# A chunked scan ahead of two MLP stages: one load issued earlier, nine cleared tiles on another engine, one chunk's decay scans moved behind a solver

## The chip, the cores and the metric

The kernel runs on one core of a Trainium2 chip. The metric is the device time of one execution in microseconds (us), lower is better. The engines are named as in the profile: PE (TensorE), DVE (VectorE), ACT (ScalarE), POOL (GpSimd) and SP (SyncE, which here only issues transfers).

## The reference, cut to what matters

```python
def _attn_ref(r, k, v, w, a, b):              # each (4, 8, 768, 40): 32 heads, 768 steps
    state = np.zeros((B, H, D, D))
    for t in range(S):
        y[:, :, t] = np.einsum('bhd,bhde->bhe', rt, state)
        Sa = np.einsum('bhde,bhe->bhd', state, at)
        state_decay = state * wt[:, :, None, :] - np.einsum('bhd,bhe->bhde', Sa, bt)
        state = state_decay + np.einsum('bhd,bhe->bhde', vt, kt)

def reference(...):
    x = _attn_ref(...)                        # as 3072 rows of 320
    x = _moe_ref(x, ...)                      # rms norm, gated MLP, 320 -> 1536 -> 320
    return _moe2_ref(x, ...)                  # 8 experts, 320 -> 1024 -> 320, Sinkhorn weights
```

The change touches the first stage alone, a linear recurrence over 768 steps in each of 32 heads.

## The kernel before, in words

**The scan.** The 768 steps are cut into `NC` = 12 chunks of `C` = 64. Inside a chunk the recurrence becomes small matrix products. For chunk n:

- DVE builds the decays from `w`: two scans along 1040 columns, `decay_after(n)` (L1055, tile `q_ex`) and `decay_before(n)` (L1072, tile `p_ex`), and with them the scaled `a_t` (L1082, `scale_a`) and `x_bk` (L1090, `scale_x`, two halves).
- PE makes the lower triangular matrices (`make_lm`, `pair<-a_t,x_bk`), DVE masks them into `lm` (L1094, `mask_lm`).
- The 16 x 16 diagonal blocks of these matrices are inverted on POOL, step after step (`solve`, L727 to L740, tiles `l_in`, `tt`, `tt_tmp`, `zz`). To bring them into its layout SP writes them to memory with eight transfers (`put_l`, L446, to `l_scratch`) and reads them back (`get_l`, L455, to `l_in`). The result goes out (`put_tz`, L464, `t_scratch` and `z_scratch`) and comes back as `t_m` (`get_t`, L475, six transfers), `z_d` (`get_zd`, L484, four) and `z_f` (`get_zf`, L493, four).
- PE completes the inverse: `make_m` (`pair<-t_m,lm`), `add_mv` (`pair<-uv_s,lm`, needs `v`), `make_t32` (`pair<-m_s,z_d`, needs `z_d`), `make_z32` (`pair<-z_d,m_s`), `make_m2`, `add_g` and `make_z12`, with DVE and ACT copying between them (`copy_m2`, L878, tile `m_s`).
- PE then makes U, its product into the state, its transposes (L1628), the product with `r` (`make_ruv`, `pair<-r_t,uv_t`, needs `r`), the output (`make_y`, `pair<-ruv,bk_s`, and `add_gr`, `pair<-r_t,g_n`).

**The order.** It is written out by hand. Every engine has one loop over i from -3 or -2 to 11. In iteration i the engines work on chunk i's output part, on chunk i+1's completion of the inverse (`make_m` to `make_z12`), on chunk i+2's matrices and solver, and on chunk i+3's decays. An engine runs its instructions in order, and a wait holds all that is queued behind it. Semaphores tie the engines together.

**SP's order** in iteration i: `put_y(i-1)`, `put_tz(i+1)`, loads of `a` and of `b`, `k` (`load_a`, `load_x`, L426 and L435), `put_l(i+2)`, `get_t(i+1)`, `get_l(i+2)`, `get_zd(i+1)`, `get_zf(i+1)`, `load_w(i+4)` (L422), two `load_check`s (L413), a piece of the MLP's weights. So the solver of a chunk starts only when SP has issued `put_l` and `get_t` and `get_l`, and the next `put_l` follows the solver's end by `put_tz` and the loads.

**ACT's order** in iteration i: `copy_u(i)`, then `load_r(i)` (L905, two transfers, waits for `pe_y` of chunk i-1), `copy_ut` twice (L858), `copy_bk` twice (L866), `copy_gn`, `load_v(i+1)` (L898), `copy_m2(i+1)`, `copy_w(i+1)`, `copy_z12(i+1)`. The tile `r_t` has one buffer, so its load has to wait until `add_gr` of the chunk before has read it.

**The checks.** `check(n)`, n = 0 to 15, on DVE (L1048) takes the extremes of a sixteenth of `w`, for a branch to a slow path that ordinary data don't take. Two of them stand at the end of DVE's iterations -3 to 4.

**The start.** POOL clears 14 tiles with memsets, builds three masks, and counts in `pool_set`. Nine of the memsets (L690: `g_t`, `uv_s`, `t_m`, `z_d`, `m_s`, two `z_f`, `w_s`, `g_n`) stand last. DVE first clears two tiles, then waits for the masks (`NSET_EYE`), copies them (L1200, L1203) and starts the first decay scan.

**After the scan** two MLP stages run for most of the time, block by block, on weights that POOL splits into high and low parts.

Of the kernel before, what the change touches and what calls it, by code (L numbers as in the profile page):

```python
# [5 lines left out]
F32 = mybir.dt.float32  # L6
# [7 lines left out]
P = 128  # L14
# [8 lines left out]
def build_program(nc, r, k, v, w, a, b, r_T, k_T, v_T, w_T, a_T, b_T, v_S, moe_w_gate, moe_w_val,  # L23
# [42 lines left out]
    NCHK = 16  # L66
# [122 lines left out]
    w_any = cc("w_any", [P, 1], F32)  # L189
    chh = Carve(h_off, h_end)  # L190
# [58 lines left out]
    with ctx:  # L249
# [18 lines left out]
        pool_set = sem("pool_set")  # L268
        q_ready = sem("q_ready")
# [99 lines left out]
        NSET_DVE, NSET_RAW, NSET_EYE, NSET_POOL = 4, 2, 9, 18  # L369
# [33 lines left out]
        def _(sp):  # L403
# [160 lines left out]
            go()  # L564
            for i in range(-3, NC):
                if valid(i - 1):
                    put_y(i - 1)
                if valid(i + 1):
                    put_tz(i + 1)
                if i > -3 and valid(i + 3):  # L570
                    load_a(i + 3)
                    load_x(i + 3)
                if valid(i + 2):
                    put_l(i + 2)
                if valid(i + 1):
                    get_t(i + 1)
# [10 lines left out]
                if i > -3 and 2 * (i + 3) + 1 < NCHK:  # L587
                    load_check(2 * (i + 3))
                    load_check(2 * (i + 3) + 1)
# [83 lines left out]
        def _(pool):  # L673
            pool.memset(x_raw[:, :, :, :, :], 0.0).then_inc(pool_set, 1)
# [13 lines left out]
            for t in (g_t[:, :], uv_s[:, :, :, :], t_m[:, :, :, :], z_d[:, :, :, :], m_s[:, :, :, :], z_f[0][:, :, :, :],  # L688
                      z_f[1][:, :, :, :], w_s[:, :], g_n[0][:, :, :, :]):
                pool.memset(t, 0.0).then_inc(pool_set, 1)  # L690
# [143 lines left out]
        def _(act):  # L834
# [89 lines left out]

            act.wait_ge(pool_set, NSET_POOL)
            for i in range(-2, NC):
                if valid(i):
                    copy_u(i)
                    load_r(i)
                    copy_ut(i, 0)  # L930
                    copy_ut(i, 1)
# [5 lines left out]
                if valid(i + 1):  # L937
                    load_v(i + 1)
                    copy_m2(i + 1)
                    copy_w(i + 1)  # L940
                    copy_z12(i + 1)
# [90 lines left out]
        def _(dve):  # L1032
# [175 lines left out]
            for i in range(-3, NC):  # L1208
                if i == -2:
                    dve.wait_ge(pool_set, NSET_POOL)  # L1210
                if valid(i + 2):
# [18 lines left out]
                if i == NC - 1:  # L1230
                    dve.wait_ge(yc_stored[0], 64 * (NC // 2))
                    dve.sem_inc(chunk_seen, 1)
                    front_lo(0)
                if valid(i + 3):
# [16 lines left out]
                if 2 * (i + 3) + 1 < NCHK:  # L1251
                    check(2 * (i + 3))
                    check(2 * (i + 3) + 1)
                if i == 5:
# [245 lines left out]
        def _(pe):  # L1500
# [239 lines left out]
            go()  # L1740
            for i in range(-2, NC):
# [258 lines left out]
```

## Time and profile before

| | |
|---|---|
| median of 3 runs | 2314.11 us (2302.54 to 2321.43) |
| the profiled execution's own time | 2304.08 us |
| its span in the trace | 2302.4 us |
| PE busy | 2180.1 us, 95% of the span |
| DVE, ACT, POOL busy | 746.8, 446.7, 522.5 us |
| first PE instruction of the scan | 22.8 us after the span's start |
| first PE instruction of the MLP stages | 499.1 us |
| mean granted TensorE clock | 0.986 of full |

The page gives averages over the span. The change lies in its first 500 us, where no engine is busy all the time; there the trace has to be read row by row: who waits, for whom, and what ends that wait.

### The profile page before, as it was taken

The numbers are of one execution on the slowest core, as the hardware profiler recorded it, in microseconds if no ns is written. First come the engines' busy times: TensorE is split into PE (matmuls) and PEld (weight loads), VectorE is DVE, ScalarE is ACT, GpSimd is POOL, SyncE is SP. The second block draws the span as 40 slices with busy tenths as digits, with TensorE's granted clock in tenths as the row PEclk, the third lists the DMA queues.
The fourth block names the chain that finished last, engine by engine and source line by source line (L and its number), as shares of the span: only waits on it lengthen the run. The fifth ranks groups of instructions, "written<-read, shape, count | busy, mean of one in ns | idle before, by whom it ended". The sixth has DMA issues, their size and how long they took to land.

```text
span 2302.4 us, 52551 instructions
## 1 busy us (share of the span) xinstructions
PE 2180.1 (95%) x22030; PEld 1975.1 (86%) x22030; DVE 746.8 (32%) x1172; ACT 446.7 (19%) x705; POOL 522.5 (23%) x695
## 2 busy tenths in 40 slices
PE   2788888889999999999999999999999999999999
PEld 1778888878888888999999999999999999999998
DVE  7456555232222221622222222222222222222222
ACT  0121212222222222111111111111111111111111
POOL 5456454244222225220300200300200300200000
PEclk9998999999999999999999999999999999999999
DMA  3555555331000001010100100100100100100000
GB/s 85 105 110 106 109 99 102 68 80 30 15 9 5 23 0 51 15 36 0 50 0 4 48 0 0 51 0 5 46 0 0 50 0 5 36 0 0 15 23 30
DMA packets 216079, 81.09 MB, mean 35 GB/s; under 512 B 180736, under 2 KB 200192, under 8 KB 215936
## 3 DMA queue, kind: packets, MB, share of 16 engines
q1 hardware_dynamic: 160016, 71.10, 12.9%
q10 hardware_dynamic: 55920, 7.87, 2.2%
q8 instruction: 117, 1.92, 0.4%
q14 instruction: 26, 0.21, 0.0%
HBM read 66.34 MB, written 12.58 MB: 34 GB/s over the span
## 4 chain that ended last, share of the span: by engine, by line
PE 91%; DMA 3%; issue 2%; POOL 1%; DVE 1%; SPq 1%; ACTq 0%; ACT 0%; DVEq 0%; POOLq 0%
PE pair L1823 42%; PE pair L1835 35%; PE pair L1510 13%; DMA r_t<-in_r_T_dram 2%; PE pair L1659 1%; DMA uv_s<-in_v_dram 0%; PE pair L1580 0%; PE pair L1628 0%; SPq L446 0%; ACTq L905 0%; POOL tt L737 0%; POOL tt_tmp L732 0%; PE pair L1812 0%; DVE mask L1200 0%; DMA stage<-in_moe_w_val_dram 0%
## 5 line engine op out<-in xcount | busy, mean ns | idle before, releaser
L1835 PE MATMUL pair<-e_dn,h_hi 128*128 128x320 f32 x3072 | 680.1, 308 | 0.0
L1823 PE MATMUL pair<-x_hi,e_up 128*128 (+1 forms) x1920 | 625.3, 391 | 0.0
L1378 DVE SCALAR_TENSOR_TENSOR h_lo<-pair,h_hi 128x512 fp32r<-128x512 f32 x384 | 265.5, 691 | 958.7 <-ACT h_hi L999 958.4
L1835 PEld LDWEIGHTS pair<-e_dn,h_hi 128*128 128x128 f32 x3072 | 529.1, 188 | 30.0 <-issue 0.5
L1835 PE MATMUL pair<-e_dn,h_lo 128*128 128x320 f32 x1536 | 474.6, 309 | 0.0
L1823 PE MATMUL pair<-x_lo,e_up 128*128 (+1 forms) x1152 | 453.6, 394 | 0.0
L999 ACT ACTIVATE h_hi<-pair 128x512 fp32r<-128x512 f32 x384 | 230.0, 599 | 1146.3 <-PE pair L1823 1146.3
L1823 PEld LDWEIGHTS pair<-x_hi,e_up 128*128 128x128 f32 x1920 | 360.6, 188 | 66.0
L1835 PEld LDWEIGHTS pair<-e_dn,h_lo 128*128 128x128 f32 x1536 | 288.3, 188 | 0.0
L1823 PEld LDWEIGHTS pair<-x_lo,e_up 128*128 128x128 f32 x1152 | 216.2, 188 | 33.5
L696 POOL CAST e_up<-stage 128x512 fp32r<-128x512 f32 x48 | 29.4, 613 | 837.0 <-PE pair L1835 811.4
L785 POOL TENSOR_TENSOR h_lo<-prod,h_hi 128x512 fp32r<-128x512 f32 x72 | 98.3, 1365 | 271.2 <-ACT h_hi L986 271.0
L1357 DVE TENSOR_TENSOR prod<-silu,pair 128x512 f32<-128x512 f32 x72 | 49.5, 688 | 260.3 <-PE pair L1823 260.3
L1835 PE MATMUL pair<-wo_dn,h_hi 128*128 128x320 f32 x576 | 127.6, 308 | 1.3 <-POOL h_lo L785 1.3
L1823 PE MATMUL pair<-x_hi,wg_up 128*128 (+1 forms) x360 | 119.2, 396 | 0.8 <-issue 0.8
L1823 PE MATMUL pair<-x_hi,wv_up 128*128 (+1 forms) x360 | 116.7, 389 | 0.0
L1835 PEld LDWEIGHTS pair<-wo_dn,h_hi 128*128 128x128 f32 x576 | 99.2, 188 | 7.3 <-POOL h_lo L785 1.7
L737 POOL TENSOR_TENSOR tt<-tt,tt_tmp 128x15 f32<-128x15 f32 (+4 forms) x180 | 92.7, 515 | 14.1
L1391 DVE SCALAR_TENSOR_TENSOR acc<-pair,gates,acc 128x320 f32 (+1 forms) x168 | 80.9, 545 | 36.8 <-PE pair L1835 36.8
L1835 PE MATMUL pair<-wo_dn,h_lo 128*128 128x320 f32 x288 | 89.0, 309 | 0.0
L1823 PE MATMUL pair<-x_lo,wg_up 128*128 (+1 forms) x216 | 85.0, 393 | 0.0
L732 POOL TENSOR_TENSOR tt_tmp<-l_in,tt 128x15 f32<-128x15 f32 (+4 forms) x180 | 81.7, 454 | 14.1
(165 smaller groups left out, 2002.7 us busy)
## 6 DMA issues: line engine op xcount, KB each, us to landing
stage<-in_moe_w_dram SPq DMA_DIRECT2D x96, 128.0 KB, 2.7
stage<-in_moe_w_dram SPq DMA_DIRECT2D x64, 160.0 KB, 3.0
w_ext<-in_w_T_dram SPq DMA_DIRECT2D x48, 80.0 KB
x_raw<-in_b_T_dram SPq DMA_DIRECT2D x24, 160.0 KB
x_raw<-in_k_T_dram SPq DMA_DIRECT2D x24, 160.0 KB
a_raw<-in_a_T_dram SPq DMA_DIRECT2D x24, 160.0 KB
w_chk<-in_w_dram SPq DMA_DIRECT2D x16, 240.0 KB, 4.0
uv_s<-in_v_dram ACTq DMA_DIRECT2D x24, 160.0 KB, 3.8
```

What stands on the lines that cost most here:

```text
L696: pool.tensor_copy(hi, src).then_inc(split_step, 1)
L732: pool.tensor_tensor(tt_tmp[:, 0:rest, 0:cols], l_now[:, s, s + 1:BLK].unsqueeze(2).broadcast_to([P, rest, cols]), tt[:, s, 0:cols].unsque ...
L737: pool.tensor_tensor(tt[:, s + 1:BLK, 0:cols], tt[:, s + 1:BLK, 0:cols], tt_tmp[:, 0:rest, 0:cols], ALU.subtract).then_inc(solve_step, 1)
L785: pool.tensor_tensor(h_lo[:, i % 2, :], prod[:, i % 2, :], h_hi[:, i % 2, :].bitcast(F32), ALU.subtract).then_inc(lo_done, 1)
L999: act.activation(h_hi[:, fc % 2, :], h_bank[fc % 4][:, :], ACT.Relu).then_inc(relu_done, 1)
L1357: dve.tensor_tensor(prod[:, i % 2, :], silu[:, i % 2, :], h_bank[2 * par + 1][:, :], ALU.mult).then_inc(pair_free, 1)
L1378: dve.scalar_tensor_tensor(out=h_lo[:, fc % 2, :], in0=h_bank[fc % 4][:, :], scalar=0.0, in1=h_hi[:, fc % 2, :].bitcast(F32), op0=ALU.max, ...
L1391: dve.scalar_tensor_tensor(out=dst, in0=acc_bank[j][:, 0:DM], scalar=gate, in1=dst, op0=ALU.mult, op1=ALU.add).then_inc(acc_added, 1)
L1510: return pe.matmul(dst, lhs, rhs, start=start, stop=stop, skip_group_check=True)
L1659: last = pe.transpose(p_w[0:LANES, 2 * C * j:2 * C * j + LANES], two(g_t, 0, j), ident[0:LANES, 0:LANES])
L1823: last = pe.matmul(bank[:, :], weights[:, wt, cols], x[:, xt, at], start=(i == 0), stop=(i == len(parts) - 1))
L1835: last = pe.matmul(acc_bank[j][:, 0:DM], h[:, fc % 2, cols], weights[:, part, fc, :], start=(fc == 0 and i == 0), stop=(fc == chunks - 1 a ...
```

## The change

- **r behind V.** ACT issues `load_r(i + 1)` in iteration i, right behind `load_v(i + 1)`, in place of `load_r(i)` behind `copy_u(i)`. It still waits for `pe_y`.
- **Nine tiles cleared by ACT.** POOL's nine memsets go. POOL first clears one column, `zero_col`, and ACT copies it, broadcast, over the nine tiles. Their count is a new semaphore, `act_set`, for which SP waits ahead of its loop, PE ahead of its first matmul, DVE in iteration -2, and ACT ahead of its loop. `pool_set` now counts to 9.
- **The first T ahead of L.** In iteration -1 SP issues `get_t(0)` right behind `put_tz(0)`, ahead of the loads and of `put_l(1)`. The other chunks' `get_t` stay where they were.
- **The third chunk's scans behind the first solver.** In iteration -1 DVE waits for all of `solve(0)` ahead of `decay_after(2)`.
- **The checks.** Two checks still stand at the end of DVE's iteration -3, none in -2, and the rest in -1 to 5. The evaluation of all moves from iteration 5 to 6.

```diff
@@ SP @@
             sp.wait_ge(pool_set, NSET_POOL)
             go()
+            sp.wait_ge(act_set, NSET_ACT)
+            go()
             for i in range(-3, NC):
...
+                if i == -1:
+                    get_t(0)
                 if i > -3 and valid(i + 3):
                     load_a(i + 3)
                     load_x(i + 3)
                 if valid(i + 2):
                     put_l(i + 2)
-                if valid(i + 1):
+                if i >= 0 and valid(i + 1):
                     get_t(i + 1)
...
-                if i > -3 and 2 * (i + 3) + 1 < NCHK:
-                    load_check(2 * (i + 3))
-                    load_check(2 * (i + 3) + 1)
+                if i > -2 and 2 * (i + 2) + 1 < NCHK:
+                    load_check(2 * (i + 2))
+                    load_check(2 * (i + 2) + 1)
@@ POOL @@
+            pool.memset(zero_col[:, :], 0.0).then_inc(zero_set, 1)
...
-            for t in (g_t[:, :], uv_s[:, :, :, :], t_m[:, :, :, :], z_d[:, :, :, :], m_s[:, :, :, :], z_f[0][:, :, :, :],
-                      z_f[1][:, :, :, :], w_s[:, :], g_n[0][:, :, :, :]):
-                pool.memset(t, 0.0).then_inc(pool_set, 1)
@@ ACT @@
+            act.wait_ge(zero_set, 1)
+            for t in (g_t[:, :], uv_s[:, :, :, :].rearrange("p r h x -> p (r h x)"),
...
+                rows, cols = t.shape
+                act.activation(t, zero_col[0:rows, :].broadcast_to([rows, cols]), ACT.Copy).then_inc(act_set, 1)
+            act.wait_ge(act_set, NSET_ACT)
             act.wait_ge(pool_set, NSET_POOL)
             for i in range(-2, NC):
                 if valid(i):
                     copy_u(i)
-                    load_r(i)
                     copy_ut(i, 0)
...
                     load_v(i + 1)
+                    load_r(i + 1)
                     copy_m2(i + 1)
@@ DVE @@
+                    dve.wait_ge(act_set, NSET_ACT)
...
+                if i == -1:
+                    dve.wait_ge(solve_step, SOLVE)
+                    dve.sem_inc(chunk_seen, 1)
                 if valid(i + 3):
                     decay_after(i + 3)
...
-                if 2 * (i + 3) + 1 < NCHK:
-                    check(2 * (i + 3))
-                    check(2 * (i + 3) + 1)
-                if i == 5:
+                if i == -3 or i > -2 and 2 * (i + 2) + 1 < NCHK:
+                    check(2 * max(i + 2, 0))
+                    check(2 * max(i + 2, 0) + 1)
+                if i == 6:
@@ PE @@
+            go()
+            pe.wait_ge(act_set, NSET_ACT)
```

ACT's queue before, in iteration 1 (from `copy_u(1)`); `uv_s<-pair` is U, `uv_s<-in_v_dram` the load of V, `m_s<-pair` is `copy_m2(2)`:

```order
L851 ACTIVATE uv_s<-pair 64x16x40 [waits pe_ut,pe_ds,pe_u]
L851 ACTIVATE uv_s<-pair 64x16x40
L905 DMA r_t<-in_r_T_dram 40x32x32 [waits pe_y]
L905 DMA r_t<-in_r_T_dram 40x32x32
L858 ACTIVATE uv_t<-pair 104x2x512 [waits pe_ruv,pe_ut] x2
L866 ACTIVATE bk_s_105<-pair 128x2x320 [waits pe_y,pe_bk] x2
L872 ACTIVATE g_n_119<-pair 104x8x2x40 [waits pe_y,pe_st]
L898 DMA uv_s<-in_v_dram 64x16x40 [waits pe_ds,pe_ut]
L898 DMA uv_s<-in_v_dram 64x16x40
L878 ACTIVATE m_s<-pair 128x512 [waits pe_z12,pe_m2]
```

and the same place now:

```order
L856 ACTIVATE uv_s<-pair 64x16x40 [waits pe_ut,pe_ds,pe_u]
L856 ACTIVATE uv_s<-pair 64x16x40
L863 ACTIVATE uv_t<-pair 104x2x512 [waits pe_ruv,pe_ut] x2
L871 ACTIVATE bk_s_105<-pair 128x2x320 [waits pe_y,pe_bk] x2
L877 ACTIVATE g_n_119<-pair 104x8x2x40 [waits pe_y,pe_st]
L903 DMA uv_s<-in_v_dram 64x16x40 [waits pe_ds,pe_ut]
L903 DMA uv_s<-in_v_dram 64x16x40
L910 DMA r_t<-in_r_T_dram 40x32x32 [waits pe_y]
L910 DMA r_t<-in_r_T_dram 40x32x32
L883 ACTIVATE m_s<-pair 128x512 [waits pe_z12,pe_m2]
```

The two loads of r have moved from ahead of the copies of the transposes to between V and `copy_m2`.

SP's queue before, in iteration -1 from `put_tz(0)` on; `lm_111` and `l_in_128` belong to chunk 1, `t_m`, `z_d`, `z_f` to chunk 0:

```order
L464 DMA t_scratch<-tt 128x256 [waits solve_step]
L464 DMA z_scratch<-zz 128x256
L426 DMA a_raw<-in_a_T_dram 40x2x512 [waits a_ready]
L426 DMA a_raw<-in_a_T_dram 40x2x512
L435 DMA x_raw<-in_b_T_dram 40x2x512 [waits x_ready]
L435 DMA x_raw<-in_k_T_dram 40x2x512 x2
L435 DMA x_raw<-in_b_T_dram 40x2x512
L446 DMA l_scratch<-lm_111 16x16x16 [waits lm_masked]
L446 DMA l_scratch<-lm_111 16x16x16 x7
L475 DMA t_m<-t_scratch 16x16x16 [waits tz_out0]
L475 DMA t_m<-t_scratch 16x16x16 x5
L455 DMA l_in_128<-l_scratch 128x256 [waits l_out1]
```

and now:

```order
L467 DMA t_scratch<-tt 128x256 [waits solve_step]
L467 DMA z_scratch<-zz 128x256
L478 DMA t_m<-t_scratch 16x16x16 [waits tz_out0]
L478 DMA t_m<-t_scratch 16x16x16 x5
L429 DMA a_raw<-in_a_T_dram 40x2x512 [waits a_ready]
L429 DMA a_raw<-in_a_T_dram 40x2x512
L438 DMA x_raw<-in_b_T_dram 40x2x512 [waits x_ready]
L438 DMA x_raw<-in_k_T_dram 40x2x512 x2
L438 DMA x_raw<-in_b_T_dram 40x2x512
L449 DMA l_scratch<-lm_111 16x16x16 [waits lm_masked]
L449 DMA l_scratch<-lm_111 16x16x16 x7
L458 DMA l_in_128<-l_scratch 128x256 [waits l_out1]
```

The six reads of T moved ahead of 14 other transfers; `get_l` now follows `put_l` directly, and `get_zd` still stands behind both.

DVE's queue before, between the masks of chunk 1 (`lm_111`) and `mask_m(0)`; `whole_124` and `p_ex_96` belong to chunk 2:

```order
L1094 TENSOR_TENSOR lm_111<-pair,mask 128x2x512 [waits pe_lm] x2
L1055 SCALAR_TENSOR_TENSOR q_ex<-w_ext_102,resets 104x1040 [waits x_ready,in_w]
L1061 TENSOR_TENSOR whole_124<-w_ext_102,q_ex 104x16 [waits q_ready]
L1065 RECIPROCAL resets<-whole_124 104x16 [waits p_ready,whole_ready]
L1072 SCALAR_TENSOR_TENSOR p_ex_96<-w_ext_102,resets 104x1040 [waits reset_ready]
L1125 TENSOR_TENSOR m_s<-pair,mask_121 128x32x16 [waits pe_m]
```

and now:

```order
L1109 TENSOR_TENSOR lm_111<-pair,mask 128x2x512 [waits pe_lm] x2
L1070 SCALAR_TENSOR_TENSOR q_ex<-w_ext_102,resets 104x1040 [waits solve_step,x_ready,in_w]
L1076 TENSOR_TENSOR whole_124<-w_ext_102,q_ex 104x16 [waits q_ready]
L1080 RECIPROCAL resets<-whole_124 104x16 [waits p_ready,whole_ready]
L1087 SCALAR_TENSOR_TENSOR p_ex_96<-w_ext_102,resets 104x1040 [waits reset_ready]
L1140 TENSOR_TENSOR m_s<-pair,mask_121 128x32x16 [waits pe_m]
```

The order is the same; the first scan has a third wait, `solve_step`.

## Rows read from the trace of the kernel before

**Rows 1.** Stretches: start:end length, busy per engine, PEclk, DMA share, GB/s.

```profile
196.00:234.00 38.00, 32.38 (x1032) 30.43 (x1022) 20.67 (x27) 7.83 (x12) 20.98 (x34) 0.91 0.57 111
272.00:306.00 34.00, 29.32 (x998) 27.53 (x1000) 19.60 (x23) 7.17 (x10) 17.06 (x34) 1.00 0.55 101
500.00:2302.00 1802.00, 1795.25 (x9889) 1613.22 (x9888) 486.05 (x857) 347.99 (x570) 286.01 (x259) 1.00 0.06 19
```

**Rows 2.** Timeline of the start: start, us, engine, line, op, out<-in [idle <-releaser].

```profile
5.82 6.87 DVE L1200 COPY mask<-both_masks 64x64 f32<-64x64 f32 x1 [2.34 <-POOL minus_half L687]
...
10.81 1.84 POOL L690 MEMSET z_f<- 128x1024 f32 x2
...
12.77 0.56 DVE L1200 COPY mask<-both_masks 64x64 f32<-64x64 f32 x1
...
13.91 2.32 DVE L1055 TENSOR_TENSOR_SCAN q_ex<-w_ext,resets 104x1040 f32<-104x1040 f32 x1
```

**Rows 3.** Stretches of the start, while `w`'s short packets end.

```profile
7.00:8.00 1.00, 0.00 (x0) 0.00 (x0) 1.00 (x3) 0.00 (x0) 1.00 (x1) 1.00 0.74 104
8.00:9.00 1.00, 0.00 (x0) 0.00 (x0) 1.00 (x3) 0.00 (x0) 1.00 (x2) 1.00 0.62 200
```

**Rows 4.** Timeline: a scan beside the first solver.

```profile
40.30 0.27 POOL L737 TENSOR_TENSOR tt<-tt,tt_tmp 128x39 f32<-128x39 f32 x1
...
48.82 2.34 DVE L1055 TENSOR_TENSOR_SCAN q_ex<-w_ext,resets 104x1040 f32<-104x1040 f32 x1
...
49.07 2.16 POOL L737 TENSOR_TENSOR tt<-tt,tt_tmp 128x39 f32<-128x39 f32 x1
```

**Rows 5.** Timeline behind the first solver, a table load before it, and landings of L446.

```profile
31.05 1.28 ACT L866 ACT_TABLE_LOAD   x1 [31.05 <-PE pair L1580]
...
55.56 0.64 SPq L464 DMA_DIRECT2D z_scratch<-zz  x1
...
63.88 2.78 SPq L475 DMA_DIRECT2D t_m<-t_scratch  x6
...
67.29 1.83 SPq L484 DMA_DIRECT2D z_d<-z_scratch  x4
...
68.31 3.36 PE L1510 MATMUL pair<-t_m,lm 64*64 64x64 f32 x58 [16.22 <-DMA t_m<-t_scratch]
...
74.10 0.27 PE L1510 MATMUL pair<-m_s,z_d 64*64 64x64 f32 x2
...
DMA to landing us min/median/max: 2.5/3.6/4.0
```

**Rows 6.** PE's waits for r: two of them, and the tile's sum.

```profile
134.15 1.99 PE L1510 MATMUL pair<-r_t,uv_t 40*64 40x64 f32 x64 [4.48 <-issue]
...
208.79 1.16 PE L1510 MATMUL pair<-r_t,uv_t 40*64 40x64 f32 x64 [3.45 <-DMA r_t<-in_r_T_dram]
...
  PE pair L1510: 17.9, 7
```

**Rows 7.** Timeline: SP's `put_l` behind the loads (chunks 1, 9), one solver step.

```profile
124.13 0.63 SPq L435 DMA_DIRECT2D x_raw<-in_b_T_dram  x1
...
125.97 4.48 SPq L446 DMA_DIRECT2D l_scratch<-lm  x8
...
140.28 2.43 POOL L737 TENSOR_TENSOR tt<-tt,tt_tmp 128x55 f32<-128x55 f32 x1
...
412.88 1.27 SPq L464 DMA_DIRECT2D z_scratch<-zz  x1
421.39 4.01 SPq L446 DMA_DIRECT2D l_scratch<-lm  x8
```

**Rows 8.** Timeline, chunk 3: r's issue, `add_gr`, and `copy_m2`.

```profile
198.90 5.88 ACTq L905 DMA_DIRECT2D r_t<-in_r_T_dram  x2
...
219.31 1.03 PE L1510 MATMUL pair<-r_t,g_n 40*40 40x64 f32 x60
...
229.16 0.60 ACT L878 ACTIVATE m_s<-pair 128x512 f32<-128x512 f32 x1 [14.20 <-PE pair L1510]
```

More of the change, by code:

```diff
@@ L189, in build_program @@
     w_any = cc("w_any", [P, 1], F32)
+    zero_col = cc("zero_col", [P, 1], F32)
     chh = Carve(h_off, h_end)
@@ L268, in build_program @@
         pool_set = sem("pool_set")
+        zero_set = sem("zero_set")
+        act_set = sem("act_set")
         q_ready = sem("q_ready")
@@ L368, in build_program @@
         SOLVE = 2 * (BLK - 1) + 2
-        NSET_DVE, NSET_RAW, NSET_EYE, NSET_POOL = 4, 2, 9, 18
+        NSET_DVE, NSET_RAW, NSET_EYE, NSET_POOL, NSET_ACT = 4, 2, 9, 9, 9
         def schedule(tail, prep):
@@ L923, in front_hi @@
                 high_part(bass.ds(BT * blk, BT), xn_hi)
+            act.wait_ge(zero_set, 1)
+            for t in (g_t[:, :], uv_s[:, :, :, :].rearrange("p r h x -> p (r h x)"),
+                      t_m[:, :, :, :].rearrange("p h g s -> p (h g s)"), z_d[:, :, :, :].rearrange("p h g s -> p (h g s)"),
+                      m_s[:, :, :, :].rearrange("p h g s -> p (h g s)"),
+                      z_f[0][:, :, :, :].rearrange("p h g s -> p (h g s)"),
+                      z_f[1][:, :, :, :].rearrange("p h g s -> p (h g s)"), w_s[:, :],
+                      g_n[0][:, :, :, :].rearrange("p r j d -> p (r j d)")):
+                rows, cols = t.shape
+                act.activation(t, zero_col[0:rows, :].broadcast_to([rows, cols]), ACT.Copy).then_inc(act_set, 1)
+            act.wait_ge(act_set, NSET_ACT)
             act.wait_ge(pool_set, NSET_POOL)
```

## The prediction

> **What bounds the kernel now.** I read the stretches first [rows 1]. From 500 us on PE is busy 1795 of 1802 us at full clock: the MLP stages are PE's own work and the change does not touch them. So all it can move lies in the first 500 us, and what it saves there comes off the end. In a stretch of one chunk, 196 to 234 us, PE works 32.4 of 38.0 us and has a granted clock of 0.91; in 272 to 306 us it has 1.00. So in the scan PE is the engine in front, but it waits some 5 us a chunk. Next I read the timeline for what ends these waits. Third, the start: PE's first matmul comes at 22.8 us, and its first real run of work at 68.31 us, behind a wait of 16.22 us for T [rows 5].
>
> **The change, part by part.** The sum is made against the profiled execution, 2304.1 us.
>
> *Clearing on ACT.* DVE's copy of a mask, 64 columns, takes 6.87 us at 5.82, while POOL's memsets run one behind the other to 12.65; the same copy at 12.77 takes 0.56 [rows 2]. The nine memsets hold it. With them gone both copies and the reductions beside them are over at about 5.8 + 2 x 0.95 + 0.2 = 7.9 us (0.95 is the time from 12.77 to the last reduction's end, the 0.2 clears the ones). Then the scan waits for `w`. Its packets are the short ones at 104 GB/s; at 8 to 9 us the rate doubles to 200, as the next loads' longer packets follow [rows 3]. So `w` is there at about 8.3, and its semaphore somewhat later: the first scan starts at 9.0 in place of 13.91, **-4.9 us** (bounds: -5.9, if only the masks count, and -3.9). The nine copies have 9328 columns in all; ACT's copy of 512 takes 0.60 [rows 8], so 10.9 us at most, behind a table load of 1.28 [rows 5]: done by 13.2 us. Who waits for it: SP ahead of a load that waits for the first scans anyway (9.0 + 5.3 = 14.3), PE, whose first matmul comes at 17.9. Cost 0; if ACT needed twice as long, it would end near 24 and take back the gain and 6 us more. The table load leaves 31.05, where it lay beside DVE's scans: 0.
>
> *Scans behind the solver.* The third chunk's first scan starts at 48.82, and a solver step of 39 elements a partition, at 40.30 still 0.27 us long, takes 2.16 beside it [rows 4]; the second scan does the same to another step (2.13, some 1.9 too many). Both go: **-3.8 us** for the end of the first solver. What is late in exchange: two scans and two small steps, 5.3 us on DVE behind the solver's end, and behind them `mask_m(0)`, which waits for T, some 10 us away. Covered. The Trainium skill (SBUF — State Buffer, Who interferes with whom) says that a DVE instruction with two SBUF inputs and a GpSimd one that reads SBUF exclude each other for the whole instruction. By it each scan costs a step 2.3 minus what had been done, which the row at 49.07 bears out (2.16). The checks leave the first solver too; they slow its steps a little, which I take as 0.
>
> *T ahead of L.* Call the first solver's end S, some 0.5 us ahead of 55.56. Before: T's reads are issued at 63.88 for 2.78 us, PE starts 1.65 us after that, and reaches `make_t32` at 74.10 = S + 19.05 [rows 5]. Now SP first waits for T's write (about 1.9 us), issues the reads, and PE can start `make_m(0)` at S + 7. But `make_t32` needs `z_d`, which still stands behind the loads (2.4 us), `put_l` (4.5) and `get_l`. And `get_l` has lost its cover: T's six reads lay between `put_l`'s issue and its landing, 2.5 to 4.0 us. Worked out: T's issue ends at S + 5.4, the loads at S + 7.8, `put_l` runs from S + 8.4 to S + 12.9, its data have landed at S + 15.0, `z_d` is issued from S + 15.6 to S + 17.4 and is there at S + 19. So `make_t32` starts when it did. The price: the second solver starts 3.3 us later, less 1.7 for the DVE work that no longer lies beside it; its `put_l(2)` starts at S + 35.6, before at 89.66 = S + 34.6. **+1.0 us** (bounds -6, if `z_d` is no limit, and +4).
>
> *r behind V.* PE waits 3.45 us for r in chunk 3, 4.48 in chunk 1, and 17.9 us over seven chunks by the tile's row; three more that carry the label "issue" (4.48, 1.39, 1.18) end the same way: 24.9 us in all [rows 6]. With r issued about 20 us earlier these go. What is late next is the copy of the first transposes, which ACT ends about when PE ends its turns, so 0 to 0.3 us. **-24.9**. The load of V, issued just ahead, has 5 us to land where PE needs it and less when PE runs faster: **+3** (0 to +6).
>
> *Clock.* A granted clock of 0.91 over 38 us is 3.4 us of PE's pace. Eight of ten chunk stretches have 0.86 to 0.91, two have 1.00 [rows 1], 30 us in all. In the two with 1.00 the wait for r was among the shortest (1.8 and 1.4 us), in the next the clock fell at 1.2. So the wait is one cause, not the only one. I take half: **-15** (0 to -30).
>
> *The solver's chain.* `put_l` -> `get_l` -> solver -> `put_tz` -> loads -> `put_l` is a ring of its own. In chunk 1 the loads end at 124.76 and `put_l` starts at 125.97, of which 0.6 is SP's own pace: 0.6 us of slack. In chunk 9 it is 7 [rows 7]; over the nine chunks 0.6 to 7, 25 in all. So the chunks 1 to 4 (5.9 us together) could not lose 4 us each as they stand. But the ring gets shorter as well: in this kernel both scans fall into the solver, whose step at 140.28 takes 2.43 us for that [rows 7]; when PE comes to r's product 3 to 6 us sooner, the first scan falls ahead of it, 2 us less. That makes 14 us for these four against 15.8 wanted, and some friction: **+2.5**.
>
> *Sum.* -4.9 - 3.8 + 1.0 = -7.7 for the start; -24.9 + 3 - 15 + 2.5 = -34.4 for the chunks. -42.1 in all: 2262.0 against 2304.1. The median of the runs shown lies 10 us above the profiled one, so I put 4 on top: **2266 us**.
>
> **The rivals.**
>
> *The solver's ring becomes the bound and gets no shorter.* For it: 0.6 us of slack in chunk 1. Against it: the scans move. Each chunk then saves no more than its slack and no more than 3.9: 22.3, and 1.4 in the last chunk, with the start 31.4: 2277.
>
> *The clock stays where it is.* For it: it fell in one chunk with 1.2 us of wait. Against it: the two chunks at 1.00. 7.7 + 24.9 - 3 = 29.6: 2278.
>
> *The wait for r only changes its name,* to the transposes' copies or the solver. Against it: ACT's copies are over before r lands. Only the start stays, 7.7 us, and a few more: 2298.
>
> *Slower: r's issue holds ACT's queue.* It took 5.88 us in chunk 3, and now it stands ahead of `copy_m2`, between the end of `add_gr` (220.3) and 229.16 [rows 8]: 8.8 us of room. Above 8.8 each us of issue is a us of each of 11 chunks; slower than before from 8.8 + 42 / 11 = 12.6 us on, at 14 us 2321. For it: it now runs beside `w`'s load, of the same short packets. The Trainium skill (DMA: Bandwidth & Descriptors, Issuing engines are not separate DMA queues) says that transfers run on the same 16 engines whoever issues them, and interleave. By this rule r and `w` stretch each other; it sets no number for this case. Against it: twice the worst issue seen is 11.8.
>
> **How the numbers follow.** Forecast 0.62, the ring 0.17, the clock 0.12, the renamed wait 0.04, ACT's queue 0.03, others 0.02. The range: with the whole clock (another -12, as the ring allows) and an early T of some use 2246; with the clock's gain gone, V at +6 and an execution like the median 2290. What can be told from no change is about 1%, 23 us: 2291 and below is faster. Faster 0.88 (forecast, ring, clock, less 0.05 for their tails, and the others), within 1% 0.09, slower 0.03.
>
> **What would show it.** The first scan at 9 us, the first solver's end at 46 to 47. `make_m(0)` some 7 us behind it, then a gap ahead of `make_t32`, which comes 19 us behind it. PE's wait for r near 0, a wait for V of some tenths. Chunk stretches of 32 to 34 us in place of 34 to 38, clocks of 0.95 and more; solvers 2 us shorter. PE's MLP part as long as before, from 457 us on. Wrong it would be if PE's idle time ahead of `make_m` grew (the ring), if `copy_m2` started behind an r issue of over 8 us, or if the clock fell in as many chunks as now.

## The result, and the profile after

The changed kernel takes 2299.09 us (median of 20 executions, 2277.26 to 2317.14) against 2308.97 us for the kernel before beside it (20 executions, 2301.21 to 2321.43): a ratio of 0.993, with an interval of 0.991 to 0.995. A second set of the changed kernel gave 2299.29 us, 0.994 (0.991 to 0.997). The ratios are of means without the executions that lie over 1.5% above the kernel's fastest (one of these 20, four of the second set's 12, three of e1's 12 below); with them the quotients of the means are 0.994, 0.998 and 0.998. The kernel is faster by 10 us in the medians, where the forecast of 2266 had 43; the direction was right. Its profiled execution took 2279.70 us, near the fast end: executions of this kernel lie up to 50 us apart (2276.6 to 2327.6), with mean granted TensorE clocks from 0.991 down to 0.972, those of the kernel before 20 us apart.

The stretches, with the columns of [rows 1]. First one of the kernel before, from 80 us to near the scan's end:

```profile
80.00:475.00 395.00, 342.98 (x10983) 322.88 (x10985) 198.17 (x243) 84.58 (x119) 183.49 (x345) 0.92 0.50 97
```

and those of the changed kernel:

```profile
196.00:234.00 38.00, 31.99 (x1036) 30.26 (x1030) 22.62 (x30) 7.82 (x11) 17.01 (x34) 0.91 0.58 114
272.00:306.00 34.00, 31.67 (x1002) 29.84 (x997) 19.28 (x25) 7.82 (x11) 16.03 (x34) 0.90 0.56 107
80.00:475.00 395.00, 346.86 (x11287) 325.71 (x11283) 210.65 (x260) 92.28 (x126) 175.27 (x345) 0.95 0.53 102
475.00:2278.00 1803.00, 1796.18 (x9892) 1614.06 (x9892) 486.57 (x858) 348.06 (x570) 287.04 (x259) 1.00 0.06 19
```

The MLP part is as long as before (1803 us); it starts at 475.06 instead of 499.06. So the profiled execution's gain, 24 us, was made in the scan. The two short stretches have clocks of 0.91 and 0.90, where the kernel before had 0.91 and 1.00, but they are cut at fixed times and not at the same work. Over 80 to 475 us the clock rose from 0.92 to 0.95.

The start, timeline:

```profile
9.05 2.33 DVE L1070 TENSOR_TENSOR_SCAN q_ex<-w_ext,resets 104x1040 f32<-104x1040 f32 x1 [1.21 <-DMA w_ext<-in_w_T_dram]
...
45.81 0.35 SPq L467 DMA_DIRECT2D t_scratch<-tt  x1
45.89 2.33 DVE L1070 TENSOR_TENSOR_SCAN q_ex<-w_ext,resets 104x1040 f32<-104x1040 f32 x1 [4.97 <-POOL zz L745]
...
50.23 2.77 SPq L478 DMA_DIRECT2D t_m<-t_scratch  x6
...
54.69 3.36 PE L1529 MATMUL pair<-t_m,lm 64*64 64x64 f32 x58 [10.59 <-DMA t_m<-t_scratch]
...
66.73 3.38 PE L1529 MATMUL pair<-m_s,z_d 64*64 64x64 f32 x64 [6.18 <-issue]
...
83.69 4.53 SPq L449 DMA_DIRECT2D l_scratch<-lm  x8
```

Against [rows 2, 5]: the first scan starts at 9.05 (13.91 before), the first solver is over at 45.7, `make_m(0)` comes 13.6 us earlier (9.0 us behind the solver's end), then PE waits 6.18 us for `z_d`, and `make_t32(0)` comes 7.4 us earlier. `put_l(2)` starts at 83.69 instead of 89.66: 6.0 us of the start get through to there, behind the second solver.

Who waited for r and for T, 80 to 440 us. Each fence is the end of one tile's view: the idle time of the tile's own engine ahead of it by releaser, then the waiters. First r's tile in the kernel before, then T's tile there:

```profile
  issue: 33.9, 16
  DMA r_t<-in_r_T_dram: 16.5, 6
...
  DVE ruv L1094: 51.8, 20
  PE pair L1510: 16.5, 6
```

```profile
  PE pair L1510: 17.6, 9
  issue: 5.9, 15
...
DMA to landing us min/median/max: 1.7/2.0/3.4
```

and the same two after the change:

```profile
  issue: 15.4, 19
  ACT uv_t L863: 0.3, 1
...
  DVE ruv L1109: 30.8, 21
```

```profile
  PE pair L1529: 22.4, 10
  issue: 19.1, 12
  DMA t_m<-t_scratch: 12.8, 6
...
DMA to landing us min/median/max: 1.6/2.0/4.4
```

The DMA of r has gone from the list of what PE waits for, as meant. The DMA of T is new in it, 12.8 us in six chunks. Iteration 3, in which T is that of chunk 4 and L that of chunk 5, shows how it comes about (the other places that name a chunk go by the iteration too):

```profile
185.44 1.22 DVE L1109 TENSOR_TENSOR lm<-pair,mask 128x1024 f32<-128x1024 f32 x1 [2.53 <-PE pair L1529]
...
187.80 4.53 SPq L449 DMA_DIRECT2D l_scratch<-lm  x8
...
192.51 3.71 SPq L478 DMA_DIRECT2D t_m<-t_scratch  x6
194.82 1.35 ACTq L903 DMA_DIRECT2D uv_s<-in_v_dram  x2
...
200.27 3.54 PE L1529 MATMUL pair<-t_m,lm 64*64 64x64 f32 x61 [3.73 <-DMA t_m<-t_scratch]
```

SP sent T to DRAM at 183.44 us, nine us ahead of its reads, but it issues its reads behind `put_l` and its eight transfers, and `put_l` waits for the masks of L, which end at 186.66 (here for SP's loads as well, so that it starts 1.1 us behind them). PE, no longer held by r, comes 3.73 us too early, and then runs the 61 products in 3.54 us, at the lower of its two clocks: in steps of 2 us the granted clock is 1.00 up to 198 us, falls during this wait, and is 0.50 from 200 to 206. In the other nine of iterations 0 to 9 `put_l` starts within 0.2 us of the masks' end. It did so in all ten in the kernel before; there T's reads stood as far behind the masks, and the wait for r covered them. The ring that now shows is: masks, `put_l`, T's reads, `make_m` and what follows, `make_lm`, masks. It passes through SP's queue and not through the solver.

A count over the same work makes the balance plain. From the timelines: when `make_m(0)` starts, the sum of PE's gaps of over 0.15 us between there and the first MLP matmul, and what is left as work (at whatever clock). The wait that ends with `make_m(0)` itself, 16.2 us before and 10.6 after, lies ahead of this part and is not in it.

| profiled execution | `make_m(0)` | gaps behind it | of them r / T / z_d | work | first MLP matmul |
|---|---|---|---|---|---|
| before | 68.3 | 58.2 | 26.3 / 0.2 / 2.7 | 372.6 | 499.1 |
| after | 54.7 | 53.4 | 5.7 / 12.8 / 7.9 | 367.0 | 475.1 |

r gave back 20.6 us; T took 12.6 of them, and z_d 5.2 (6.2 more at the start, 1.0 less later). The work is 5.6 us shorter, which goes with the higher clock. The 24 us are 13.6 of an earlier `make_m(0)`, 4.8 of gaps and 5.6 of work.

### The profile page after: what moved, and what is told of

The parts are those of the page before. It is cut to its first block, busy times and chain, and to the rows that moved or that the text cites. A ratio compares the mean times of both kernels' runs of the same rounds, so it can differ in the third digit from the quotient of the medians.

```text
span 2278.0 us, 52555 instructions
## 1 busy us (share of the span) xinstructions
PE 2174.2 (95%) x22030; PEld 1969.3 (86%) x22030; DVE 739.7 (32%) x1172; ACT 455.6 (20%) x714; POOL 491.1 (22%) x687
## 4 chain that ended last, share of the span: by engine, by line
PE 90%; SPq 3%; issue 3%; DMA 2%; POOL 2%; DVE 1%; ACT 0%; DVEq 0%; POOLq 0%
PE pair L1844 42%; PE pair L1856 35%; PE pair L1529 12%; SPq L449 1%; DMA t_m<-t_scratch 1%; SPq L478 1%; POOL tt L742 1%; POOL tt_tmp L737 0%; DVE lm L1109 0%; PE pair L1647 0%; PE pair L1833 0%; DMA a_raw<-in_a_T_dram 0%; PE pair L1678 0%; DMA z_scratch<-zz 0%; PE pair L1599 0%
## 5 line engine op out<-in xcount | busy, mean ns | idle before, releaser
L1410 DVE SCALAR_TENSOR_TENSOR acc<-pair,gates,acc 128x320 f32 (+1 forms) x168 | 80.9, 544 | 36.8 <-PE pair L1856 36.8
L1844 PE MATMUL pair<-x_lo,wv_up 128*128 (+1 forms) x216 | 84.0, 389 | 0.0
L1844 PEld LDWEIGHTS pair<-x_hi,wv_up 128*128 128x128 f32 x360 | 67.6, 188 | 14.1
```

The source lines that it names most:

```text
L1410: dve.scalar_tensor_tensor(out=dst, in0=acc_bank[j][:, 0:DM], scalar=gate, in1=dst, op0=ALU.mult, op1=ALU.add).then_inc(acc_added, 1)
L1844: last = pe.matmul(bank[:, :], weights[:, wt, cols], x[:, xt, at], start=(i == 0), stop=(i == len(parts) - 1))
```

## The experiments

**e1_r_only: the change's r part alone, in the kernel before.**

```diff
                     copy_u(i)
-                    load_r(i)
...
                     load_v(i + 1)
+                    load_r(i + 1)
```

> The kernel before with one edit: r's load is issued behind V's. Theory A (the T ring): once r is early, the path put_l, get_t, T's landing, make_m, next masks is what sets a chunk's length, and V's load now lands beside T's. Then PE's wait for r is near 0, a wait for T of 1 to 4 us stands ahead of make_m in about half of the chunks, and the profiled time is 10 to 20 us under before, 2284 to 2294. Theory B (the solver's ring): put_l starts more than 0.5 us after the masks in most chunks and solvers follow each other without slack; 2280 to 2290 too, told apart by that row. Forecast's own view (nothing takes r's place): 24.9 + 15 - 3 less, 2265 to 2270.

Measured: 2293.32 us (2281.8 to 2337.52), ratio 0.994 (0.992 to 0.996). Gaps for r fall to 7.6 us, those for T behind `make_m(0)` rise from 0.2 to 7.1 in four waits, three of them over 1 us, and the first MLP matmul starts at 489.67. The wait for T comes with r's part alone, so it does not need the changed start, though it is smaller here than the 12.8 of the changed kernel.

**e2_r_back: the changed kernel with `load_r` behind `copy_u` again.**

```diff
                     load_v(i + 1)
-                    load_r(i + 1)
...
                     copy_u(i)
+                    load_r(i)
```

> The changed kernel with one edit undone: r is loaded behind copy_u again. Only the start's edits are left. Before's start was 6 us longer to put_l(2) than after's: if the chunks behind are as before, 2298 (profiled), 0.997 to 0.998 of before. If r's edit were worth nothing, it would be as the changed kernel, 2280.

Measured: 2301.83 us, ratio 0.998 (0.996 to 1.000). `put_l(2)` stays at 83.7, but gaps for r are 25.8 us again, those for T are 0, and the first MLP matmul starts at 492.36, 17.3 us later than after. The start alone is worth 4 to 5 us; the r part on top of it 3 by the medians and 10 by the ratios, though the profiled executions lie 17 apart.

**e3_t_back: `get_t(0)` behind `put_l(1)` again.**

```diff
-                if i == -1:
-                    get_t(0)
...
-                if i >= 0 and valid(i + 1):
+                if valid(i + 1):
                     get_t(i + 1)
```

> The changed kernel with the first T again behind put_l(1). By my working T first costs 3.3 us at the second solver and gives PE nothing ahead of make_t32: then put_l(2) starts 1 to 4 us earlier than the 83.7 us of the changed kernel and the time is 1 to 4 us less. If T first was worth its place, put_l(2) starts later and the time is 2 to 5 us more.

Measured: 2284.77 us (2278.4 to 2320.26), ratio 0.994 (0.990 to 0.998). `make_m(0)` comes at 61.53, yet `make_t32` at 66.42 (66.73) and `put_l(2)` at 82.0, 1.7 us ahead of the changed kernel's profiled execution; in its four further ones `put_l(2)` starts at 82.9 to 84.7. So fetching the first T ahead of L costs 1 to 3 us there, for the reason the prediction gave (`z_d` and `get_l` come later); it had put this at 1.0. The first MLP matmul, 473.32, is not told apart from the changed kernel's, which starts between 473.7 and 479.4, and seven executions are too few to read the median.

**e4_after_again: the changed kernel, unchanged.**

> The changed kernel once more, for its spread: eight of 20 executions took 2277 to 2292 us with a granted clock of 0.985 to 0.991, twelve 2296 to 2317 with 0.973 to 0.985. Theory C (the clock decides): a profiled execution of 2295 or more shows the same waits and a longer time at half the clock, in the chunks. If instead a wait is longer in it, the clock only follows.

Measured: 2299.29 us (2276.61 to 2327.61), ratio 0.994. Over these 32 executions of the kernel the time follows the granted clock with a correlation of -0.95. The profiled one took 2284.13 us, so it shows none of those over 2295, for which it was meant.

**e6_no_scan_wait: without DVE's wait for the first solver.**

```diff
-                if i == -1:
-                    dve.wait_ge(solve_step, SOLVE)
-                    dve.sem_inc(chunk_seen, 1)
```

> The changed kernel without the wait that puts the third chunk's scans behind the first solver. The first solver (33.0 to 45.7 us in the changed kernel) ends 3 to 4 us later, near 49.5, and so does all behind it: 2 to 4 us more at the same clock. If the scans cost the solver nothing, no difference.

Measured: 2304.28 us (2279.07 to 2325.8), ratio 0.992 (0.988 to 0.995). The first solver ends at 50.1 instead of 45.7, `put_l(2)` starts at 86.4 instead of 83.7. The prediction had 3.8 us for these two scans; the solver shows 4.4, and 2.7 of them get through to there. The times of the two kernels are not told apart.

**e7_v_early: V's load ahead of `copy_gn`, so that it lands before T's reads run.**

```diff
+                if valid(i + 1):
+                    load_v(i + 1)
                 if i >= 0 and valid(i + 1):
                     copy_gn(i + 1)
                 if valid(i + 1):
-                    load_v(i + 1)
                     load_r(i + 1)
```

> The changed kernel with V's load issued ahead of copy_gn, some 3 us earlier. If V's packets beside T's reads make T late (chunks 3 and 4, T lands 4.2 to 4.4 us after its last issues in place of 1.7 to 2.7), then the landing of the last T read moves: V now lies beside put_l's writes and T's first reads, so the waits ahead of make_m change by 1 to 3 us in chunks 3 and 4, to the better if V is through first. If V has nothing to do with it, the waits ahead of make_m stay at 15 us in sum and the time within 3 us.

Measured: 2284.02 us (2276.2 to 2320.85), ratio 0.988 (0.985 to 0.992). In the profiled execution the gaps for T stay, 15.2 us against 12.8. V's load beside T's reads is not what makes T late. Whether it helps in another way stays open: two of six executions lie above 2295, too few to tell.

**e8_warm: twelve idle products of PE ahead of its wait for T,** so that PE has work while it waits (they are added work, and their output is not used).

```diff
+                wait_pos(pe, m2_copied, n)
+                go()
+                wait_pos(pe, ruv_masked, 2 * n)
+                go()
+                if n > 0:
+                    for x in range(12):
+                        mm(p_t[:, 0:P], ident[:, :], ident[:, :])
                 pe.wait_ge(t_in_done, 96 * (n + 1))
                 pe.wait_ge(lm_masked, 2 * n + 2)
-                wait_pos(pe, m2_copied, n)
-                go()
-                wait_pos(pe, ruv_masked, 2 * n)
```

> The changed kernel with 12 needless matmuls (128 columns each, about 1.5 us) on PE ahead of the wait for T in chunks 1 to 11, so that PE is at work there while it waits. Theory C (the clock decides, and falls for PE's waits): the granted clock rises to 0.990 or more in nearly all executions, their spread shrinks from 50 us to under 20, and the median falls by 5 to 15 us although 11 x 1.5 us of work were added. If the clock falls for another reason, or follows and does not lead, the spread stays and the time rises by 5 to 16 us.

Measured: 2314.56 us, ratio 1.003 (1.001 to 1.006), median clock 0.984, the same as the changed kernel's. In the profile the waits for T are gone and PE was busy in more of the scan, but its clock from 80 to 475 us was 0.92, not above the changed kernel's 0.95. The twelve products took 2.9 us or more in each of 11 chunks, twice the 1.5 that were expected, some 33 us in all, and the kernel became 15 us slower. PE's other gaps, 45 us, stayed, so this tries T's wait alone.

**e9_look1, e9_look2, e9_look3: the changed kernel three more times, profiled.**

> The changed kernel, one execution with its trace, taken as it falls, to see one of the slower executions (2296 to 2328 us, granted clock 0.972 to 0.985). If the clock is lost in the scan for PE's waits, such a trace has more or longer stretches at half the clock ahead of 480 us, and the MLP part is 1803 us long as in the first profile. If it is lost in the MLP part, that part is 10 to 40 us longer.

> As e9_look1: a further execution of the changed kernel with its trace.

> As e9_look1: a further execution of the changed kernel with its trace.

Measured: 2283.24, 2278.77 and 2281.58 us. All had a clock of 0.987 to 0.989, so none of them shows an execution above 2295 us. Where those lose their time was left to f1. They do show how far profiled executions of one kernel differ: in these three and in that of e4 the gaps for T are 6.1 to 12.2 us, the work 367.9 to 371.8, and the first MLP matmul starts at 473.7 to 479.4.

**e5_t_first_all and e10_t_first_again: T's reads ahead of `put_l` in every iteration,** behind the loads of the next chunk.

```diff
                     load_x(i + 3)
+                if valid(i + 1):
+                    get_t(i + 1)
                 if valid(i + 2):
                     put_l(i + 2)
-                if i >= 0 and valid(i + 1):
-                    get_t(i + 1)
```

> The changed kernel with get_t ahead of put_l in every iteration, behind the loads. Theory A (the T ring: put_l, get_t, T, make_m, masks): T then lands 4 to 5 us earlier against the masks, the waits ahead of make_m (15.4 us in 9 places of the changed kernel's profile) go, and the profiled time falls by 5 to 15 us to 2265 to 2275, unless get_l, now 3 us later, makes the solver's ring the bound. Theory B (that ring): put_l starts over 0.5 us behind the masks in most chunks and the time stays at 2275 to 2290 or rises.

> T first in every iteration once more: its six executions took 2280 to 2292, without one of the slow ones. If its clock is steadier for a reason, at least eight of ten further executions lie under 2295; if it was luck, as with the changed kernel, about half lie above.

Measured: 2282.5 us (2280.41 to 2291.64), 0.990 (0.987 to 0.993), and again 2282.38 us (2275.6 to 2298.12), 0.992 (0.989 to 0.995). T's wait shrinks to 0.7 us between 80 and 440 us (profile of e5), and `z_d` takes some of its place, since its reads stand behind `get_l`, which waits for `put_l`'s landing:

```profile
101.14 3.41 PE L1527 MATMUL pair<-m_s,z_d 64*64 64x64 f32 x64 [3.01 <-issue]
...
138.35 1.89 PE L1527 MATMUL pair<-m_s,z_d 64*64 64x64 f32 x41 [2.92 <-issue]
```

The first MLP matmul is no earlier than after (477.38), and the profiled time, 2282.4, missed the 2265 to 2275 of theory A. It was theory B whose row came: `put_l` starts over 0.5 us behind the masks in eight of ten iterations, because SP now reaches it late, behind the solver's end, the loads and T's reads. Yet the median is 17 us lower (4 to 8 by the ratios, whose intervals overlap): of 12 executions one lies above 2295, of the changed kernel's 35 there are 18.

**f1_after_four and f2_before_four: both kernels with the loop over experts ended after four of eight** (four experts are missing from the output; the loops of all engines run to 4 in place of `E`). They ask where the executions differ, in the scan or in the expert loop.

> The changed kernel with its loop over experts ended after four of eight (the output leaves four experts out); start, scan and first MLP are untouched. Question: where do executions of the changed kernel differ by up to 50 us (2277 to 2328)? Theory Scan: the clock is lost ahead of the expert loop, where all low records of the profiled execution lie; then the spread in microseconds stays as it is (lowest to highest 35 us or more, with some third of the executions 20 us or more above the lowest), and one minus the clock, times the time, stays 20 to 60 us. Theory Experts: the loss comes in the loop, so with half of it gone the spread falls to 25 us or less. Against the four-expert kernel before (f2), theory Scan: medians 5 to 12 us apart, lowest times 20 to 25 us apart, as for the whole kernels. If the loss were in the loop and only there, the two medians would stand nearer to the 24 us of the profiled executions.

> The kernel before with its loop over experts ended after four of eight, as in f1. Theory Scan: lowest to highest about 20 us, as for the whole kernel (2297 to 2318), lost pace (one minus the clock, times the time) near 39 us. Theory Experts: spread near 10 us and lost pace near 25 us.

Measured: f1 1595.1 us (1586.33 to 1624.59), f2 1621.3 us (1617.58 to 1624.69). With half of the experts gone, f1 still spreads over 38 us, and one minus the clock times the time is still 20.7 to 58.5 us; but one execution, 1624.6, makes most of that, and the other five lie within 14 us. f2 spreads over 7 us, where 20 were expected of the scan and 10 of the experts, and its lost pace, 38.9 to 48.6 us, is that expected of the scan. This speaks for the scan as the place where the executions part, without settling it. f1's profiled execution was the second slowest of six, 1600.1 us. Stretches of f1's PE, then of the changed kernel's: length, busy, clock, DMA share, GB/s.

```profile
80.00:120.00 40.00, 36.57 (x1186) 0.91 0.58 118
120.00:160.00 40.00, 35.11 (x1111) 0.91 0.59 120
...
240.00:280.00 40.00, 32.55 (x1046) 0.91 0.63 113
280.00:320.00 40.00, 36.18 (x1071) 0.83 0.47 96
```

```profile
80.00:120.00 40.00, 35.87 (x1201) 1.00 0.67 133
120.00:160.00 40.00, 34.48 (x1162) 0.98 0.57 107
...
240.00:280.00 40.00, 34.64 (x1220) 1.00 0.60 110
280.00:320.00 40.00, 36.65 (x1166) 0.91 0.62 119
```

Up to the first MLP matmul both run the same program. f1's starts at 485.26, 10.2 us later; its gaps behind `make_m(0)` sum to 54.9 us (53.4) and its work to 375.5 (367.0). Behind that both are at full clock. So this pair parts in the scan, by its clock. The medians of f1 and f2 lie 26 us apart, which is outside the 5 to 12 us expected of them; six and five executions are few for a kernel that spreads over 38 us, and I take no more from it than that.

**f3_t_zd_first and h1_f3_again: e5, and the four reads of `z_d` ahead of `get_l` as well.**

```diff
                     put_l(i + 2)
+                if valid(i + 1):
+                    get_zd(i + 1)
                 if valid(i + 2):
                     get_l(i + 2)
-                if valid(i + 1):
-                    get_zd(i + 1)
```

> The changed kernel with T's reads ahead of put_l in every iteration (as e5) and the four reads of z_d issued between put_l and get_l instead of behind get_l. Theory Ring (what binds the scan now is put_l, the landing of its eight transfers, T and z_d, masks, put_l): PE's wait ahead of make_t32 falls from 7.6 us in all (e5, 80:440) to 3 or less, the ten put_l spread over 3 to 8 us less than in e5, and the first MLP matmul starts at 470 to 474 (e5: 477.4); median 2274 to 2281. Rival Solver: get_l comes 1 to 1.5 us later in each chunk, and the solver's ring binds in its place: the first MLP matmul at 477 or later, median 2282 to 2290.

> The same kernel as f3, measured again, since six executions are few where other kernels had a third of theirs 20 us or more above their median. Theory (T's wait is what let the clock fall in the scan, so with it gone the upper group goes too): at most one execution in six above 2295, median 2273 to 2284, ratio to before 0.984 to 0.990. Rival (six executions near each other were chance): two or more above 2295 and a median over 2284, as for the changed kernel itself.

Measured: 2276.16 us (2266.13 to 2282.56), ratio 0.987 (0.984 to 0.990), and again 2277.88 us (2269.54 to 2294.45), 0.988 (0.984 to 0.992). This is the fastest version, 29 us below the kernel before and 22 below the changed one (12 to 15 by the ratios), and none of its 12 executions lies above 2295. Its timeline in chunk 3:

```profile
186.36 2.77 SPq L478 DMA_DIRECT2D t_m<-t_scratch  x6
189.31 5.54 SPq L449 DMA_DIRECT2D l_scratch<-lm  x8
...
194.98 2.48 SPq L487 DMA_DIRECT2D z_d<-z_scratch  x4
195.40 2.02 PE L1527 MATMUL pair<-t_m,lm 64*64 64x64 f32 x61
```

T's products start with no wait and at the upper clock: 2.02 us for the 61 that took 3.54. The expectation for the profile was missed in f3, where the first MLP matmul came at 477.27 (470 to 474 was expected), and met in the repeat, 471.99. The two profiled executions, 2282.56 and 2277.04 us, are no faster than the changed kernel's five (2278.8 to 2284.1). So the gain in the median lies in what differs from execution to execution, and no trace here shows it at work. The fastest execution is 10 us below the changed kernel's fastest (2266.1 against 2276.6). What holds `put_l` is another thing now: in eight of ten iterations it starts 1.4 to 8.5 us behind the masks, since SP comes to it only behind the solver's end. That is the solver's ring of the prediction.

**g1_f3_r_back: f3 with `load_r` behind `copy_u`** (the edit of e2, made in f3).

> f3 (T and z_d read ahead of put_l and get_l) with r's issue put back behind copy_u. Theory Chain of waits: r's early issue and T's early issue each pay only with the other, since T's wait takes what r's wait gives up; then g1 loses most of what f3 gained, PE waits 18 us or more for r (80:440), the first MLP matmul starts at 488 to 496, and the median is 2293 to 2303 (17 us or more above f3's 2276). Rival Own worth: r's issue is worth no more here than beside the late T (2302 against 2299): median 2277 to 2284.

Measured: 2307.25 us (2295.92 to 2317.11), ratio 0.999 (0.997 to 1.001): 31 us above f3, beyond even the range of the first theory (2293 to 2303). PE's gaps for r are back at 26.0 us, those for T are 0, and behind the longest of them, in chunks 3, 4 and 6, the 64 products take 1.99 us where they take 1.16 at full clock:

```profile
191.29 1.99 PE L1527 MATMUL pair<-r_t,uv_t 40*64 40x64 f32 x64 [6.09 <-issue]
...
231.92 1.99 PE L1527 MATMUL pair<-r_t,uv_t 40*64 40x64 f32 x64 [4.86 <-issue]
```

With e2 and the changed kernel this makes a square (medians in us, ratios to the kernel before):

| | T and z_d behind L | T and z_d ahead |
|---|---|---|
| r behind `copy_u` | 2301.8, 0.998 | 2307.2, 0.999 |
| r behind V | 2299.1, 0.993 | 2276.2 and 2277.9, 0.987 and 0.988 |

The kernel before had medians of 2305.5 to 2309.8 beside these sets, so the ratios are the fairer measure. Alone r's edit is worth 3 us by medians (10 by ratios). SP's alone shows nothing clear: it loses 5 by medians and 3 by ratios, whose intervals overlap (0.996 to 1.000 and 0.997 to 1.001). Together they give 24 to 26 by medians and 23 to 25 by ratios. A wait that is removed pays in full only if the next one in the chain goes too.

**g2_f3_t0_back: f3 with only T(0) behind `put_l(1)`.**

```diff
-                if valid(i + 1):
+                if i != -1 and valid(i + 1):
                     get_t(i + 1)
                 if valid(i + 2):
                     put_l(i + 2)
+                if i == -1:
+                    get_t(0)
```

> f3 with T(0) behind put_l(1) again (z_d(0) stays ahead of get_l(1)). Theory Start: as in e3, put_l(1) starts 2.5 us earlier and put_l(2) 1 to 4 us earlier (f3: 88.0), so the first MLP matmul starts 1 to 4 us ahead of f3's 477.3 in executions of the same clock, and the median is 2272 to 2276. Rival Later rings: the start's gain is given back by the third or fourth chunk, where T waits anyway; median 2276 to 2280.

Measured: 2279.93 us (2268.03 to 2304.44), ratio 0.986 (0.984 to 0.989), first MLP matmul at 472.57. `put_l(1)` came 4.4 us earlier than in f3, but `put_l(2)` at 88.8, not earlier than f3's 88.0: what T(0) costs at the start was gone by the next chunk. The eight issues of `put_l(1)` took 7.1 us there (5.9 in f3), and the second solver started 0.7 us earlier and ended 1.1 us later than f3's. The time is not told apart from f3's.

## Why the prediction was wrong, step by step

- *First scan at 9.0, ACT's clears for nothing:* right (9.05; the clears end long before anything that waits for them).
- *First solver 3.8 us shorter:* right; it ends 9.3 us earlier in all, 8.7 forecast, and e6 puts 4.4 on the scans. The Trainium skill (SBUF — State Buffer, Who interferes with whom) has a DVE instruction with two SBUF inputs and a GpSimd one that reads SBUF exclude each other; by that an estimate for two scans of 2.3 us is up to 4.6, and the 4.4 agree.
- *T first costs 1.0:* right in its mechanism, with PE waiting ahead of `make_t32` for `z_d`. `make_t32` came 21.0 us behind the solver's end where 19.0 was forecast, and `make_m(0)` 9.0 where 7 was: SP waited 3.6 us for T's write and not 1.9. e3 puts the cost at 1.7 (1 to 3). The start as a whole gave 6.0 at `put_l(2)` instead of 7.7.
- *r's wait, -24.9:* right in mechanism and near in size (-20.6 over the same work). V's price of 3 us did not show: the gaps in front of V's products fell (one of 0.8 us against 4.1 in all, 80 to 440 us).
- *The solver's ring, +2.5:* this step failed. I followed `put_l` to `get_l` to the solver and asked how late the solver would be. The same SP queue has T's reads behind `put_l`, and PE needs these first. [Rows 5] had shown it for the first chunk (a wait of 16.22 us for T), and I took that for a matter of the start. In the chunks T's reads were in time because r's wait held PE back. Once r was early, PE caught up with T: 12.6 us more of waits there, where the ring had 2.5 for all that would take r's place. e1 shows it (T's wait comes with the r part alone), e2 and g1 (with r late it is 0), and e5 and f3 (it goes when T's reads move).
- *Clock, -15:* this step failed by its size. It assumed that a wait less would be a wait less, where much of the wait was only moved. In the profiled pair the work fell from 372.6 us to 367.0, 5.6 of the 15. In the medians one minus the clock times the time went from 39.2 us (all executions of the kernel before) to 36.8, and to 22.8 both with e5 and with f3, each with its repeat. So 16 us of clock were there to be had, near the 15 of the sum, in the kernels where r's and T's waits are both gone. It is not as clean as that: e1, with T late, has 27.5. That r's and T's places together go with the clock is what the square shows. Why is not shown; filling T's wait alone with products (e8) did not raise it.
- *r's issue holding ACT's queue:* it did not; it takes 1.4 to 3.6 us in the chunks.
- *The median 4 us above the profiled execution:* it was 19.4 above. Executions of the kernels with r early and T late spread over 50 us and more, 32 of 68 above 2295 us, and nothing in the profile before announced it. In f1's profiled execution it was the scan that took longer; none above 2295 us was profiled. What makes one execution lose the clock from 80 to 160 us and another keep it, with gaps that sum to nearly the same, stays open.

Of the 33 us that separate the median from the forecast, 17.7 are in the profiled execution (2279.7 against the sum's 2262.0): 10.1 of T (12.6 where the ring had 2.5), 9.4 of clock, 4.3 of r and 0.3 of the start (`make_t32` 7.4 us earlier where 7.7 was put), less 6.4 for V (gaps 3.4 shorter where 3 more were put). Other executions of the changed kernel would split this otherwise, as e9 shows. The other 15.4 lie between 4 and 19.4, the distance of the median to the profiled execution. The nearest rival was that the wait for r only changes its name: it named the transposes' copies and the solver as what would follow, not T, and its 2298 met the median for a reason that it did not give. The rival of the unchanged clock had 2278, next to the profiled execution, by luck as well: it took the whole of r's wait as won, gave T nothing, and the clock did gain some.

## What to carry to other kernels

When a wait is removed, go through everything else that its engine waits for in the same round, and write down how late each would be if the engine came sooner by the whole wait; a reader queue that serves several of them (here SP: `put_l`, then T, then z_d) is read in its own order. An edit that looks small alone (3 to 10 us) and one that alone shows no gain at all can be worth 24 to 26 together, so a chain of waits is tested in a square and not one by one. And where a profile shows one execution, ask for the spread before a median is forecast: here 15 us of the miss lay between the profiled execution and the median, with the granted clock in the scan as its measure.

## What the runs showed of the hardware

The same program, with sums of gaps 1.5 us apart, did its work up to the first MLP matmul in 367.0 us in one execution and 375.5 in another, whose granted clock from 80 to 475 us was 0.93 against 0.95; over 32 executions 0.01 of mean clock went with 25 us. In the changed kernel the clock fell from 1.00 to 0.50 within PE's wait of 3.73 us at 196 to 200 us. Filling T's waits with idle products (e8) left the median clock at 0.984. The median clock was 0.990 in f3 and in e5, 0.988 in e1, 0.984 in the changed kernel and 0.982 in g1. T's reads from DRAM took 1.6 to 4.4 us to land behind `put_l` (median 2.0) and 1.6 to 6.3 in f3 (median 4.0), where they run beside `put_l`'s eight transfers. It cost little there, two waits of 4.0 us in all, because they were asked for 6 us sooner.
